# An attention and two expert layers on one core: the high halves of the weights split two products ahead, the second batch's last rows turned between down products, seven raw places for the second layer

### Which function is being tuned?

```python
def _attn_ref(q, k, v, proj):
    ...
    mask = q_bucket[:, :, :, None] == k_bucket[:, :, None, :]
    scores = scale * np.matmul(q, k.transpose(0, 1, 3, 2))
    scores = np.where(mask, scores, -1000000000.0)
    ...
    return np.matmul(attn, v)

def _moe_ref(x, w_gate, w_val, w_out, rms_g):      # x: 1536 x 512, w_gate and w_val: 512 x 1536
    rms = np.sqrt(np.mean(x * x, axis=-1, keepdims=True) + 1e-06)
    xn = x / rms * rms_g
    g = xn @ w_gate
    silu = g * (1.0 / (1.0 + np.exp(-g)))
    return (silu * (xn @ w_val)) @ w_out

def _moe2_ref(x, w_skip, w_gate, w1, w2):          # w1: 8 x 512 x 1024, w2: 8 x 1024 x 512
    do_compute = x @ w_skip > 0
    xc = x[do_compute]
    logits = xc @ w_gate
    e_idx = np.argmax(logits, axis=1)
    ...
    for e in range(E):
        mask = e_idx == e
        h = np.maximum(xc[mask] @ w1[e], 0.0)
        y[mask] = gate_w[mask, None] * (h @ w2[e])
    out[do_compute] = xc + y
    return out
```

### Which lines change?

- ScalarE makes the high half of a weight piece at its step `at` for the step two products later (`AHEAD = 2`); VectorE's low half stays at the step of `PUMP`. One piece of each pair moves from product 8 to product 10, and the first two pairs have lists of their own, since three items (not two, plus one between) are now split during the end of the attention.
- The low halves of the first batch's tokens (`split_first_x_lo`, seven of 128x768) go from VectorE to GpSimd. GpSimd sums the second batch's tokens one pair later.
- In the last pair the transposes of three tiles of tokens stand between and behind the last down products, and the order of the transposes, scores and copies behind them is changed.
- The second layer has seven raw places in the place of five: two more lie in room that is free by then. The places, their semaphores and the order of the first loads follow.

```diff
@@ -28,6 +28,7 @@
     SLOTS, MORE_SLOTS = 9, 2
+    RAW = STAGES + 2
     E, F2 = w1.shape[0], w1.shape[2]
...
@@ -135,6 +136,7 @@
     most = alloc(ctx, "most", [P, 1], i32)
+    raw_more = alloc(ctx, "raw_more", [P, ITEM])
     x_flat = x_ops[:, :, :, :, :].rearrange("p o h k n -> p (o h k n)")
...
@@ -175,7 +177,7 @@
     s_x_hi, s_x_lo, s_w_sum = signal("s_x_hi"), signal("s_x_lo"), signal("s_w_sum")
-    s_load = [signal(f"s_load{i}") for i in range(STAGES)]
+    s_load = [signal(f"s_load{i}") for i in range(RAW)]
     s_hi, s_lo = signal("s_hi"), signal("s_lo")
...
@@ -334,12 +336,22 @@
+    def raw_of(i):
+        if i < FIRST or (i - FIRST) % RAW < STAGES:
+            return weight_raw[:, i % STAGES if i < FIRST else (i - FIRST) % RAW]
+        return xs_flat[:, 2 * DM:2 * DM + ITEM] if (i - FIRST) % RAW == STAGES else raw_more[:, :]
     def wait_loaded(engine, i):
-        stage, pr = i % STAGES, i // KINDS
-        if i < FIRST and i % KINDS in (W_GATE_SUMS, W_VAL_SUMS):
-            engine.wait_ge(s_w_sum, n_w_sum(pr, (i % KINDS) // 2))
+        pr, kind = divmod(i, KINDS)
+        if i < FIRST and kind in (W_GATE_SUMS, W_VAL_SUMS):
+            engine.wait_ge(s_w_sum, n_w_sum(pr, kind // 2))
+        elif i < FIRST:
+            engine.wait_ge(s_load[kind], DMA * (pr + 1))
         else:
-            engine.wait_ge(s_load[stage], DMA * (i // STAGES + 1 - (PAIRS if stage in (W_GATE_SUMS, W_VAL_SUMS) else 0)))
+            turn, place = divmod(i - FIRST, RAW)
+            engine.wait_ge(s_load[place], DMA * ((PAIRS if place in (W_GATE, W_VAL, W_OUT) else 0) + turn + 1))
...
@@ -432,21 +444,24 @@
-    PIECES_AT = {0: 1, 2: 1, 3: 2, 5: 1, 6: 2, 7: 2, 8: 1}
+    PIECES_AT = {0: 1, 2: 1, 3: 2, 5: 1, 6: 2, 7: 2, 10: 1}
+    PIECES_OF_FIRST = ({0: 1, 2: 1, 3: 1, 5: 1, 6: 1, 7: 2, 10: 1}, {0: 2, 2: 1, 3: 2, 5: 1, 6: 2, 7: 2, 10: 2})
+    AHEAD = 2
...
         pieces = iter(pieces)
-        for u in range(UNITS, UNITS + 2):
+        for u in range(UNITS, UNITS + 3):
             order["attention", u] = [next(pieces), next(pieces)]
-        order["table"] = [next(pieces), next(pieces)]
         n = FIRST
         for pr in range(PAIRS):
-            left = 2 * KINDS if pr < PAIRS - 1 else 4
+            pieces_at = PIECES_OF_FIRST[pr] if pr < len(PIECES_OF_FIRST) else PIECES_AT
+            left = sum(pieces_at.values()) if pr < PAIRS - 1 else 4
             for at in range(2 * PRODUCTS):
                 here = order["product", pr, at] = []
-                for _ in range(PIECES_AT.get(at, 0)):
+                for _ in range(pieces_at.get(at, 0)):
                     if left > 0:
...
@@ -475,6 +490,10 @@
+    def high_pieces(pr, at):
+        n = 2 * PRODUCTS * pr + at + AHEAD
+        return PUMP["product", n // (2 * PRODUCTS), n % (2 * PRODUCTS)] if n < 2 * PRODUCTS * PAIRS else []
...
@@ -492,21 +511,27 @@
         def load_item(i):
-            stage = i % STAGES
-            if i >= STAGES:
-                wait_item(sp, i - STAGES)
-                if i - STAGES < FIRST and (i - STAGES) % KINDS in (W_GATE, W_VAL):
-                    sp.wait_ge(s_w_sum, n_w_sum((i - STAGES) // KINDS, (i - STAGES) % KINDS // 2))
+            place = i % KINDS if i < FIRST else (i - FIRST) % RAW
+            if i >= FIRST + RAW:
+                wait_item(sp, i - RAW)
+            elif i == FIRST + STAGES:
+                sp.wait_ge(s_x_lo, PRODUCTS * B)
+            elif i == FIRST + STAGES + 1:
+                sp.wait_ge(s_y, n_y(PAIRS - 1, 3))
+            elif i >= KINDS:
+                wait_item(sp, i - KINDS)
+                if place in (W_GATE, W_VAL):
+                    sp.wait_ge(s_w_sum, n_w_sum(i // KINDS - 1, place // 2))
             src = items[i][1]
-            dst = weight_raw[:, stage]
+            dst = raw_of(i)
             if len(src.shape) == 3:
                 dst = dst.rearrange("p (k n) -> p k n", k=src.shape[1])
-            sp.dma_start(dst, src).then_inc(s_load[stage], DMA)
+            sp.dma_start(dst, src).then_inc(s_load[place], DMA)
...
             for i, _ in PUMP[key]:
-                if i + STAGES < ITEMS:
-                    load_item(i + STAGES)
+                if i + RAW < ITEMS:
+                    load_item(i + RAW)
...
@@ -539,9 +564,12 @@
             load_item(KINDS * pr + W_OUT)
-        for i in range(FIRST, FIRST + 3 + STAGES):
+        for i in range(FIRST, FIRST + STAGES + 1):
             load_item(i)
+        for i in range(3):
+            load_item(FIRST + RAW + i)
         load_after("end")
+        load_item(FIRST + STAGES + 1)
         store_result(B - 1)
...
@@ -706,7 +734,7 @@
-        def project_out(pr, c):
+        def project_out(pr, c, tiles=range(HB)):
             b, fp = divmod(pr, FPAIRS)
...
@@ -716,7 +744,7 @@
             first, last = fp == 0 and c < 2, fp == FPAIRS - 1 and c >= 2
-            for t in range(HB):
+            for t in tiles:
                 bank = half * HB + t
...
@@ -763,15 +791,17 @@
                     project_out(pr - 1, DOWN_AFTER.index(at))
-        for c in range(4):
+        for c in range(3):
             project_out(PAIRS - 1, c)
+        project_out(PAIRS - 1, 3, (0, 1))
+        transpose_y(NT - NB, HB)
+        transpose_y(NT - NB + 1, HB + 1)
+        project_out(PAIRS - 1, 3, (2,))
+        transpose_y(NT - NB + 2, HB + 2)
+        wait_moved(pe, PAIRS - 1, 2 * PRODUCTS - 2)
         for t in range(HB):
-            transpose_y(NT - NB + t, HB + t)
-        for t in range(HB):
+            score_y(NT - NB + t)
             transpose_y(NT - HB + t, t)
-            if t == 0:
-                wait_moved(pe, PAIRS - 1, 2 * PRODUCTS - 2)
-            score_y(NT - NB + t)
         for t in range(HB):
...
@@ -964,7 +994,7 @@
             cols = slice(0, ITEM) if piece is None else slice(piece * BANK, (piece + 1) * BANK)
-            act.copy(weight(i, 0)[:, cols], weight_raw[:, i % STAGES, cols]).then_inc(s_hi)
+            act.copy(weight(i, 0)[:, cols], raw_of(i)[:, cols]).then_inc(s_hi)
...
@@ -1009,17 +1039,18 @@
                 split_x_hi(0, u - UNITS + 5)
-            if UNITS <= u < UNITS + 2:
+            if UNITS <= u < UNITS + 3:
                 for i, piece in PUMP["attention", u]:
...
         act.wait_ge(s_pv, GROUPS)
-        act.activation(table_scratch[:, :], ident[:, 0:1], ACT.Silu).then_inc(s_table)
         for n in (5, 6):
             split_x_hi(0, n)
-        for i, piece in PUMP["table"]:
-            split_item_hi(i, piece)
+        act.activation(table_scratch[:, :], ident[:, 0:1], ACT.Silu).then_inc(s_table)
+        for at in range(AHEAD):
+            for i, piece in PUMP["product", 0, at]:
+                split_item_hi(i, piece)
...
@@ -1048,8 +1079,8 @@
-        def move_y(b, half):
-            for t in range(0, HB, 2):
+        def move_y(b, half, tiles=range(0, HB, 2)):
+            for t in tiles:
                 act.wait_ge(s_y, n_y((b + 1) * FPAIRS - 1, 2 if half == 1 else 3, t))
...
@@ -1069,7 +1100,7 @@
                     act_split_hi(pr, 1)
-                for i, piece in PUMP["product", pr, at]:
+                for i, piece in high_pieces(pr, at):
                     split_item_hi(i, piece)
...
@@ -1088,10 +1119,12 @@
             split_item_hi(i, piece)
-        for half in (1, 0):
-            move_y(B - 1, half)
-        for n in range(0, NB, 2):
-            act_copy_yt(NT - NB + n, (HB + n) % NB)
+        move_y(B - 1, 1)
+        move_y(B - 1, 0, (0,))
+        act_copy_yt(NT - NB, HB)
+        act_copy_yt(NT - NB + 2, HB + 2)
+        move_y(B - 1, 0, (2,))
+        act_copy_yt(NT - HB + 1, 1)
         act.activation(table_scratch[:, :], ident[:, 0:1], ACT.Exp).then_inc(s_table)
...
@@ -1215,7 +1248,7 @@
             dve.wait_ge(s_hi, n_pieces(i, 1 if piece is None else piece))
-            dve.tensor_tensor(weight(i, 1)[:, cols], weight_raw[:, i % STAGES, cols], weight(i, 0)[:, cols].bitcast(f32),
+            dve.tensor_tensor(weight(i, 1)[:, cols], raw_of(i)[:, cols], weight(i, 0)[:, cols].bitcast(f32),
                               ALU.subtract).then_inc(s_lo)
...
@@ -1251,20 +1284,13 @@
                 make_penalty(u + 2)
-            if UNITS - 5 <= u < UNITS:
-                split_x_lo(0, u - UNITS + 5)
-            if UNITS <= u < UNITS + 2:
+            if UNITS <= u < UNITS + 3:
                 for i, piece in PUMP["attention", u]:
...
-        for n in (5, 6):
-            split_x_lo(0, n)
-        for i, piece in PUMP["table"]:
-            split_item_lo(i, piece)
         dve.wait_ge(s_route_w, DMA)
         dve.tensor_copy(route_w[:, :, E:E + 1], skip_w.unsqueeze(2)).then_inc(s_skip)
-        dve.wait_ge(s_scaled, GROUPS)
...
@@ -1553,6 +1579,10 @@
+        def split_first_x_lo(n):
+            pool.wait_ge(s_x_hi, n + 1)
+            pool.tensor_tensor(x_ops[:, n, 1], A_OPS[n], x_ops[:, n, 0].bitcast(f32), ALU.subtract).then_inc(s_x_lo)
...
@@ -1611,12 +1641,16 @@
                 sum_weights(0, (j - 3) // 2)
```

(6 more changed lines are left out.)

### Where does the old version spend its time?

The page is one execution under the profiler, slowest core; times in us unless marked ns, Lnnn a source line. Parts: engine busy times, 40 slices in busy tenths (PEclk is TensorE's granted clock), DMA queues, the critical chain, the costliest instruction groups (busy, mean ns, idle before and its releaser), DMA issues.

```text
span 754.5 us, 12483 instructions
## 1 busy us (share of the span) xinstructions
PE 693.0 (92%) x4081; PEld 627.4 (83%) x4081; DVE 574.9 (76%) x1071; ACT 462.6 (61%) x926; POOL 277.7 (37%) x483
## 2 busy tenths in 40 slices
PE   4999999999999976799998999999999999999985
PEld 4899999999899865688888888888988888788774
DVE  1999989998889987785667688766666666689884
ACT  2988888889888877634353355434333453577671
POOL 6554554556654641462318241322321003013101
PEclk9999999999999999799999999999999995999998
DMA  4122020215120000211211221521123346698991
GB/s 147 38 90 84 23 86 23 84 50 161 24 84 22 22 1 29 85 56 57 84 56 30 83 84 56 195 85 56 36 77 112 118 144 224 224 342 308 326 339 44
DMA packets 43876, 78.99 MB, mean 105 GB/s; under 512 B 3993, under 2 KB 22433, under 8 KB 43808
## 3 DMA queue, kind: packets, MB, share of 16 engines
q1 hardware_dynamic: 41680, 74.26, 29.8%
q0 software_dynamic: 1280, 3.65, 1.3%
q10 hardware_dynamic: 848, 0.22, 0.1%
HBM read 63.99 MB, written 8.39 MB: 96 GB/s over the span
## 4 chain that ended last, share of the span: by engine, by line
PE 39%; DVE 11%; DMA 5%; issue 4%; ACT 4%; POOL 0%; POOLq 0%; DVEq 0%; ACTq 0%; SPq 0%
PE psum L704 18%; PE psum L725 12%; DMA weight_raw<-in_moe_w_dram 5%; DVE w_split L1218 5%; PE psum L882 2%; ACT w_split L967 2%; PE psum L842 2%; PE psum L745 1%; PE psum L783 1%; DVE tokens L1312 1%; DVE x_ops L1213 1%; DVE x_ops L1460 1%; ACT tokens L1038 1%; DVE tokens L1324 1%; DVE x_ops L1218 1%
## 5 line engine op out<-in xcount | busy, mean ns | idle before, releaser
L704 PE MATMUL psum<-x_ops,w_split 128*128 128x384 f32 x1008 | 194.2, 344 | 21.1 <-DVE tokens L1312 19.0
L704 PEld LDWEIGHTS psum<-x_ops,w_split 128*128 128x128 f32 x1008 | 179.7, 192 | 31.9 <-DVE tokens L1312 24.6
L1218 DVE TENSOR_TENSOR w_split<-weight_raw,w_split 128x512 fp32r<-128x512 f32 (+1 forms) x174 | 156.2, 926 | 47.6 <-ACT w_split L967 46.4
L967 ACT CAST w_split<-weight_raw 128x512 fp32r<-128x512 f32 (+1 forms) x174 | 123.4, 752 | 15.4 <-DMA weight_raw<-in_moe_w_dram 15.3
L1187 DVE CUSTOM_DVE_ANT_0 masked<-psum,penalty 128x768 f32<-128x768 f32 x96 | 91.4, 952 | 23.7 <-issue 12.7
L926 ACT CAST et_hi<-psum 128x384 fp32r<-128x384 f32 x192 | 88.6, 488 | 33.5 <-PE psum L614 32.9
L1196 DVE TENSOR_TENSOR et_lo<-psum,et_hi 128x384 fp32r<-128x384 f32 x192 | 97.1, 546 | 1.4 <-ACT et_hi L926 0.7
L933 ACT ACTIVATE exps<-masked,row_bias 128x768 f32<-128x768 f32 x96 | 91.2, 950 | 10.0 <-DVE row_bias L1187 9.7
L614 PE MATMUL psum<-ident,exps 128*128 128x128 f32 x576 | 92.0, 273 | 4.9 <-DVE et_lo L1196 3.9
L725 PE MATMUL psum<-w_split,act_hi 128*128 128x512 f32 x288 | 90.8, 396 | 0.0
L614 PEld LDWEIGHTS psum<-ident,exps 128*128 128x128 f32 x576 | 69.0, 140 | 11.5 <-issue 6.0
(11 more groups left out here) (168 smaller groups left out, 1230.0 us busy)
## 6 DMA issues: line engine op xcount, KB each, us to landing
weight_raw<-in_moe_w_dram SPq DMA_DIRECT2D x64, 512.0 KB, 5.4
q_lh<-q_hl SPq DMA_DIRECT2D x32, 192.0 KB, 3.0
weight_raw<-in_moe_w_gate_dram SPq DMA_DIRECT2D x12, 512.0 KB, 3.5
weight_raw<-in_moe_w_val_dram SPq DMA_DIRECT2D x12, 512.0 KB, 3.5
weight_raw<-in_moe_w_out_dram SPq DMA_DIRECT2D x12, 512.0 KB, 3.6
v_raw<-in_v_dram SPq DMA_DIRECT2D x8, 384.0 KB, 4.9
y_rows<-tokens SPq DMA_DIRECT2D x12, 256.0 KB, 3.6
out_dram<-tokens SPq DMA_DIRECT2D x12, 256.0 KB, 3.8
```

The source lines that it names most:

```text
L704: m = pe.matmul(psum[:, bank_of(at), 0:HALF], weight(i + of_sums, part)[:, w], x_ops[:, n, x_part, kk], start=(n in (0, 1, 4) and kk == 0 ...
L967: act.copy(weight(i, 0)[:, cols], weight_raw[:, i % STAGES, cols]).then_inc(s_hi)
L1218: dve.tensor_tensor(weight(i, 1)[:, cols], weight_raw[:, i % STAGES, cols], weight(i, 0)[:, cols].bitcast(f32), ALU.subtract).then_inc(s_lo)
```

### How fast was the old version?

| | us |
|---|---|
| median of 3 runs | 756.85 (755.64 to 761.03) |
| the profiled execution, its own time | 756.27 |
| its span in the trace | 754.5 |
| mean granted clock of TensorE | 0.978 of full speed |
| PE busy | 693.0 (92%) |
| PE weight loads | 627.4 (83%) |
| VectorE busy | 574.9 (76%) |
| ScalarE busy | 462.6 (61%) |
| GpSimd busy | 277.7 (37%) |

### What happened to the run time?

Change in run time: -4.0%.

| | before, us | after, us |
|---|---|---|
| median | 756.75 (755.64 to 761.03, 4 runs) | 727.13 (725.86 to 728.45, 4 runs) |
| ratio, 95% interval | | 0.9599 (0.9555 to 0.9642) |
| profiled execution, its span | 756.27, 754.5 | 728.45, 726.3 |
| mean granted clock | 0.978 | 0.980 |

A forecast was written before the change was run, and what follows sets the result against it. TensorE was taken to set the pace in the first layer, apart from PSUM-bank waits, and TensorE and DMA to nearly fill the second; terms of 14, 2, 2, 0.5 and 1.5 us made 20 off 756.85, so 737 us (729 to 748).

The forecast's parts named there:

- the second layer: Second expert layer: TensorE and DMA nearly full; loads starting earlier and two more raw places bring some megabyte sooner, 1.5 us.
- The wait behind the high halves: First layer: high halves two products ahead end TensorE's bank wait, 11 to 12 pairs at 1.5 us, less leftovers, 14 us.
- The hand-over: From attention to first layer: seven token low halves moved to GpSimd and fewer weight pieces in the first pair return 2 us.
- The sums of the second batch: First layer: summing the second batch's tokens one pair later takes GpSimd's wide additions from a tight spot, 2 us gained.
- The reordered transposes: The later half's transposes: the same TensorE work in another order, 0.5 us gained.
- The way to a slower kernel: ScalarE blocks on missing pieces, delaying bank copies about 1 us in each of 12 pairs, near 768 us; slower: chance 0.03.

### Why the forecast of 20 us was too small

**What the measured 29.6 us are.** Two causes carry them. The main one is that ScalarE makes the high halves of the weights two products ahead, worth 18.5 us: with that alone taken back, the kernel took 745.60 us instead of 727.13, and TensorE's wait for VectorE's additions was 19.3 us again instead of 4.3. Seven raw places for the loads of the second layer instead of five are worth 7.7 us: with five, it took 734.85 us. The new order at the hand-over from attention adds 2.8 us (729.96 us with the old one), and GpSimd's later sums take 2.8 us away (724.33 us with them in their old place). Each of these two is about as large as the spread of one kernel's times, and stands on the traces told below as much as on the times. That sums to 18.5 + 7.7 + 2.8 - 2.8 = 26.2 us, if parts that were each taken back alone may be added. The other 3.4 were not taken apart: the shorter lists of pieces in the first pairs, the transposes among the last down products, and the spread of the times, 2.6 us for the changed kernel and 5.4 for the one before.

**The step that failed: the second layer.** The prediction read it as nearly full on TensorE and on the DMA engines (29.62 us busy of 32, DMA share 0.91) and so gave two more raw places 1.5 us, as a head start. This term was mis-sized about fivefold: the places were worth 7.7 us, and the layer shrank by 7.8, from 108.6 to 100.8. What was limited was neither engine but the number of places: one is taken from the issue of a load until its low half is made, 5.9 us to landing (median of 690 to 704 us, before), 1.05 us for ScalarE's cast and 1.22 us for VectorE's subtraction, 8.2 us, and what the load waits between these steps comes on top. Five places of 0.524 MB then carry at most 5 x 0.524 MB / 8.2 us = 320 GB/s of weights, and the kernel before loaded 303 GB/s of them (39 loads in 67.4 us), which is a turn of 8.65 us for a place. TensorE at its pace takes 341 GB/s of weights, as the kernel after shows (381 GB/s with all the traffic). With six places the rate was 333 GB/s of weights (368 with all the traffic) and the time 725.23 us, no different from seven; with five again all the traffic was 303 to 327 GB/s. So the loss before was a rate that fell short for the whole layer: TensorE lived on the slots that had been filled ahead (70 matmuls from 682 to 696 us), and ran dry over its last three experts (64, 61 and 50 matmuls in 14 us instead of 69 or 70). The row that the forecast rested on held the sign of it: 143 matmuls in 32 us, where TensorE's full pace of 69 or 70 in 14 us would be 159. The Trainium skill, page "SBUF — State Buffer", section "SBUF: two separate sides", puts the peak of the DMA engines' way into SBUF at about 436 GB/s; the 386 GB/s measured here agree with that as a bound, and the 318 to 332 of the kernel before lay well below it. The same section gives some 358 GB/s between HBM and a core; this core moved up to 386, loads, gathers and scatters together, and the measurement decides.

**The wait behind the high halves: right in mechanism.** The prediction said that VectorE stood behind casts that ScalarE began only after it had copied out product seven, that this cost 1.5 us in a pair, and that the change would end it. A pair went from 24.48 to 22.98 us, exactly that much. It put 14 us on this, having taken off some for leftovers; taking it back cost 18.5, which is nearer to twelve pairs at 1.5 us, and 15.4 of it lay in the first layer.

**The hand-over: too small, and one of its two reasons falls.** It was given 2 us, for moving seven low halves of the tokens to GpSimd and for fewer weight pieces in the first pair. The stretch from the layer's first matmul to its first down product shrank by 6.5 us, from 26.0 to 19.6, and TensorE's waits in it from 5.3 to 0.2, at a granted clock of 0.80 before and 0.84 after. Moving those halves had no part in the kernel's time: with them back on VectorE it took 727.32 us. The order of the pieces is 2.7 us of the 6.5. In the kernel before, two token halves and two weight halves, 5.0 us of work, and a third weight half stood ahead of VectorE's first addition, and TensorE waited 2.56 us; with the table load in front of the last token halves and the two weight pieces behind them again, the wait was 2.38 us, the stretch 22.3 us and the kernel 2.8 us slower. With the high halves not made ahead the stretch was 20.75 us, 1.2 more. What the fewer pieces are worth stays open; no run took them back alone.

**The sums of the second batch: wrong sign.** The prediction gave the later place 2 us. It cost 2.8. The four sums of 1.86 to 2.30 us now ran beside a row of VectorE's subtractions with both inputs in SBUF, and four of these took 6.94 us instead of 2.57; TensorE waited 3.82 us, where with the sums back in the old place the longest wait beside them was 1.83, and the first layer from its first down product to its last 18 product matmuls took 265.9 us instead of 268.2. VectorE's additions out of PSUM kept their 0.55 us beside the same sums. By the section "SBUF: two separate sides" of the Trainium skill's page "SBUF — State Buffer", a GpSimd instruction that reads SBUF and a VectorE instruction with two SBUF inputs take one pair of ports in turn, each for a whole instruction. The trace agrees: the three subtractions beside the sums took 1.87, 2.34 and 2.28 us and each ended about 0.55 us after a sum had ended, and the fourth, with no sum left, took 0.68 us.

**The reordered transposes: not shown.** They were given 0.5 us. The stretch between the two layers' matmuls went from 35.7 to 35.0 us, but with the same order it took 34.1 to 37.1 us in the altered kernels, so that 0.7 us shows nothing, and no run took the order back. Counted from its beginning, the last scores were done after 19.9 us instead of 21.3; TensorE then waited 3.7 us for the first gathered rows.

**The way to a slower kernel** that the prediction named was ScalarE blocking on pieces that aren't there yet and so delaying its own bank copies. It did stand 20.2 us before its weight casts, 18.1 of them until down products of TensorE had ended and once 2.1 us for GpSimd's weight sums, but this went no further: no bank copy of ScalarE's held TensorE for more than 0.2 us.

### What carries over to other kernels?

A wait for engine B can be a wait for engine A that B's program runs into first: look at what stands ahead of the releasing instruction, and move the work of A earlier, not B's. For a ring of load places, divide the bytes in flight by the time from issue to release and compare it with what the consumer takes at full pace (here at most 320 GB/s of weights, and 303 measured, against 341); a DMA share of 0.9 doesn't say that the loads are at their limit, and a count of matmuls per stretch tells a dry TensorE better than its busy time. Place wide GpSimd work beside VectorE's reads of PSUM, not beside its subtractions from SBUF to SBUF.

### What did the runs show of the hardware that was not expected?

- A long wait cost twice on TensorE. Behind the wait of 3.82 us the next six matmuls of 128x384 took 2.01 us, where six behind the wait of 1.21 us in the kernel before took 1.31, and the granted clock was 0.89 of full speed on average from 409 to 425 us, between its two levels of 1.2 and 2.4 GHz. In the kernel with five places the last 36 down matmuls took 10.23 us, in the changed kernel, which came to them without a gap, 8.42; the stretch of 717 to 728 us had a granted clock of 0.80, the one of 713 to 722 us after 1.00.
- One core's DMA engines held 378 to 386 GB/s for 42 us (662 to 704 us after): 341 GB/s in weight loads of 512 KB, and the gathers and scatters of the experts beside them.
